# Attention and a SoLU layer on one core: another order of the calls in the attention step of TensorE, VectorE, ScalarE and GpSimd

### Which function is being tuned?

```python
def _attn_ref(q, k, v):                      # q, k, v: (4, 8, 1152, 64) fp32
    q_pool = q.reshape(B, H, S // 2, 2, D).mean(axis=3)
    scores = scale * np.matmul(q_pool, k.transpose(0, 1, 3, 2))
    scores = scores - np.max(scores, axis=-1, keepdims=True)
    attn = np.exp(scores)
    attn = attn / (np.sum(attn, axis=-1, keepdims=True) + 1e-09)
    return np.matmul(attn, v)

def _moe_ref(x, w_in, w_out, g_ln):          # x: (2304, 512), w_in: (512, 1024), w_out: (1024, 512)
    h = x @ w_in
    e = np.exp(h - np.max(h, axis=-1, keepdims=True))
    solu = h * (e / (np.sum(e, axis=-1, keepdims=True) + 1e-09))
    mu = np.mean(solu, axis=-1, keepdims=True)
    var = np.mean((solu - mu) ** 2, axis=-1, keepdims=True)
    return ((solu - mu) / np.sqrt(var + 1e-06) * g_ln) @ w_out
```

### What does the change do?

Only the order of the calls inside `step` is changed, on four engines (the loads' queue, the fifth, is as it was); no call is added or left out, and no helper, buffer or wait is changed. On TensorE the second and third query transposes stand earlier among the scores, the first-pass scores 9 to 11 are spread between other calls, the values are weighed in other groups, and `bound_v` stands behind the last scores. On VectorE `row_vmax` stands behind the first-pass tile 8 in place of tile 10, `finish_max` ahead of `low_part(n, 2)`, and `low_part(n, 6)` ahead of tile 3 of head n + 2. On ScalarE the second `place_q` stands ahead of `exp_high(n, 1)`, and `place_k` calls move by one or two places. On all four `begin_projections` moves too; it does nothing but in the last heads.

```diff
--- before.py
+++ after.py
@@ -463,12 +463,12 @@
                 split_v(n)
                 split_k(n + 3)
                 low_part(n, 0)
+                begin_projections(n + 1, 0)
+                begin_projections(n, 2)
                 low_part(n, 1)
                 if n.j % 2 == 1:
                     split_q(n + 3)
-                begin_projections(n + 1, 0)
                 low_part(n, 2)
-                begin_projections(n, 2)
 
             attention(pool, step)
 
@@ -576,14 +576,14 @@
 
             def step(n):
 
-                begin_projections(n, 0)
                 if n.j % 2 == 0:
                     place_q(n + 2, 0)
                 exp_high(n, 0)
                 exp_full(n, 0)
-                exp_high(n, 1)
+                begin_projections(n, 0)
                 if n.j % 2 == 0:
                     place_q(n + 2, 1)
+                exp_high(n, 1)
                 begin_projections(n, 2)
                 exp_full(n, 1)
                 if n.j % 2 == 0:
@@ -593,16 +593,16 @@
                 exp_high(n, 3)
                 exp_full(n, 3)
                 begin_projections(n, 1)
-                place_k(n + 2, 0)
                 exp_high(n, 4)
                 exp_full(n, 4)
+                place_k(n + 2, 0)
                 exp_high(n, 5)
                 exp_full(n, 5)
                 exp_high(n, 6)
                 exp_full(n, 6)
                 exp_high(n, 7)
+                exp_full(n, 7)
                 place_k(n + 2, 1)
-                exp_full(n, 7)
                 exp_high(n, 8)
                 place_k(n + 2, 2)
                 exp_full(n, 8)
@@ -792,34 +792,34 @@
 
             def step(n):
 
+                low_part(n - 1, 8)
+                reduce_scores(n + 1, 7)
+                reduce_scores(n + 1, 8)
+                row_vmax(n + 1)
                 begin_projections(n, 3)
-                low_part(n - 1, 8)
+                reduce_scores(n + 1, 9)
                 begin_projections(n, 5)
                 begin_projections(n, 4)
-                reduce_scores(n + 1, 7)
-                reduce_scores(n + 1, 8)
-                reduce_scores(n + 1, 9)
                 reduce_scores(n + 1, 10)
-                row_vmax(n + 1)
                 reduce_scores(n + 1, 11)
                 low_part(n, 0)
                 reduce_scores(n + 1, 12)
                 reduce_scores(n + 1, 13)
                 reduce_scores(n + 1, 14)
+                finish_max(n + 1)
+                begin_projections(n, 1)
                 low_part(n, 2)
-                finish_max(n + 1)
                 reduce_scores(n + 2, 0)
-                begin_projections(n, 1)
                 reduce_scores(n + 2, 1)
                 low_part(n, 5)
                 reduce_scores(n + 2, 2)
+                low_part(n, 6)
                 reduce_scores(n + 2, 3)
+                reduce_scores(n + 2, 4)
                 begin_projections(n, 2)
-                low_part(n, 6)
-                reduce_scores(n + 2, 4)
-                begin_projections(n + 1, 0)
                 scale_of_v(n + 1)
                 normalize(n - 1)
+                begin_projections(n + 1, 0)
                 reduce_scores(n + 2, 5)
                 reduce_scores(n + 2, 6)
 
@@ -1001,67 +1001,67 @@
 
             def step(n):
 
-                score(n, 0)
-                begin_projections(n - 1, 1)
                 score_for_max(n + 1, 6)
                 if n.j % 2 == 0:
                     turn_q(n + 2, 0)
+                score(n, 0)
+                begin_projections(n - 1, 1)
+                score(n, 1)
                 score_for_max(n + 1, 7)
-                score(n, 1)
                 begin_projections(n, 3)
+                if n.j % 2 == 0:
+                    turn_q(n + 2, 1)
                 score(n, 2)
-                score(n, 3)
                 begin_projections(n - 1, 2)
                 score_for_max(n + 1, 8)
                 weigh_values(n - 1, 0)
                 weigh_values(n - 1, 1)
+                score(n, 3)
                 score_for_max(n + 1, 9)
-                score_for_max(n + 1, 10)
+                weigh_values(n - 1, 2)
                 score(n, 4)
                 if n.j % 2 == 0:
-                    turn_q(n + 2, 1)
+                    turn_q(n + 2, 2)
+                score_for_max(n + 1, 10)
                 score(n, 5)
-                if n.j % 2 == 0:
-                    turn_q(n + 2, 2)
-                weigh_values(n - 1, 2)
+                score_for_max(n + 1, 11)
                 score(n, 6)
-                score_for_max(n + 1, 11)
-                score_for_max(n + 1, 12)
                 score(n, 7)
                 weigh_values(n - 1, 3)
                 weigh_values(n - 1, 4)
                 weigh_values(n - 1, 5)
+                turn_k(n + 2, 0)
+                score_for_max(n + 1, 12)
                 score_for_max(n + 1, 13)
+                weigh_values(n - 1, 6)
                 score(n, 8)
-                turn_k(n + 2, 0)
+                score_for_max(n + 1, 14)
                 score(n, 9)
-                score_for_max(n + 1, 14)
-                weigh_values(n - 1, 6)
+                weigh_values(n - 1, 7)
                 score(n, 10)
                 score(n, 11)
-                weigh_values(n - 1, 7)
+                weigh_values(n - 1, 8)
+                weigh_values(n - 1, 9)
+                score(n, 12)
                 score_for_max(n + 2, 0)
                 score_for_max(n + 2, 1)
-                score(n, 12)
+                begin_projections(n + 1, 0)
+                weigh_values(n - 1, 10)
                 score(n, 13)
-                weigh_values(n - 1, 8)
-                begin_projections(n + 1, 0)
+                score(n, 14)
                 score_for_max(n + 2, 2)
-                score(n, 14)
+                weigh_values(n - 1, 11)
                 score(n, 15)
                 score_for_max(n + 2, 3)
-                weigh_values(n - 1, 9)
+                weigh_values(n - 1, 12)
                 turn_k(n + 2, 1)
-                weigh_values(n - 1, 10)
-                weigh_values(n - 1, 11)
                 score_for_max(n + 2, 4)
-                weigh_values(n - 1, 12)
                 weigh_values(n - 1, 13)
                 weigh_values(n - 1, 14)
-                bound_v(n + 1)
                 score(n, 16)
                 score(n, 17)
                 score_for_max(n + 2, 5)
+                bound_v(n + 1)
                 turn_k(n + 2, 2)
 
             attention(pe, step)
```

### Where does the old version spend its time?

How to read it: one execution, slowest core, us unless ns; L and a number is a source line. 1 busy time by engine, 2 the same in 40 slices (tenths; PEclk the granted TensorE clock), 3 DMA queues, 4 the chain that set the end, 5 groups by cost and what they waited for, 6 DMA issues and landing times.

```text
span 788.0 us, 21264 instructions
## 1 busy us (share of the span) xinstructions
PE 704.4 (89%) x7496; PEld 604.4 (77%) x7496; DVE 605.7 (77%) x1106; ACT 492.4 (62%) x892; POOL 433.8 (55%) x375
## 2 busy tenths in 40 slices
PE   3889898889999989999899899958899999999996
PEld 2568787877878878878788787857788888888885
DVE  5688988889889889898898998857756565655552
ACT  3388788877887888878878888754423222232321
POOL 2577978779788797797887977634010100100000
PEclk9999999999999999999999999987999999999998
DMA  4332233222432243223322322231110101001011
GB/s 150 90 106 64 77 88 108 81 60 75 113 82 75 60 105 105 60 75 92 103 75 60 101 64 47 47 108 48 62 27 15 27 13 27 21 19 27 13 27 27
DMA packets 41796, 51.68 MB, mean 66 GB/s; under 512 B 24672, under 2 KB 24672, under 8 KB 41760
## 3 DMA queue, kind: packets, MB, share of 16 engines
q1 hardware_dynamic: 41760, 51.18, 24.9%
HBM read 32.51 MB, written 4.72 MB: 47 GB/s over the span
## 4 chain that ended last, share of the span: by engine, by line
PE 58%; DVE 19%; issue 13%; DMA 4%; ACT 3%; SPq 2%; DVEq 1%; ACTq 0%; POOLq 0%; POOL 0%
PE h_ps L978 12%; PE y_ps L1099 11%; DVE chunk_max L675 9%; PE smax_ps L903 8%; PE st_ps L923 6%; PE st_ps L924 5%; DVE p_low L696 5%; PE pv_ps L946 4%; PE pv_ps L948 3%; PE pv_ps L947 3%; PE zt_ps L1079 2%; SPq L295 2%; DMA qT_low<-neg_max 1%; ACT qT_high L518 1%; PE tr_ps L883 1%
## 5 line engine op out<-in xcount | busy, mean ns | idle before, releaser
L675 DVE TENSOR_REDUCE chunk_max<-smax_ps 128x1 f32<-128x384 f32 (+1 forms) x480 | 248.1, 547 | 50.5 <-PE smax_ps L903 48.3
L531 ACT ACTIVATE p_high<-st_ps 128x576 f16<-128x576 f32 x288 | 190.8, 663 | 85.1 <-PE st_ps L924 82.0
L424 POOL TENSOR_TENSOR p_low<-p_pool,p_high 128x576 f16<-128x576 f32 x128 | 187.4, 1469 | 92.5 <-ACT p_pool L551 92.2
L903 PE MATMUL smax_ps<-kT_both,qT_high 128*128 128x384 f32 (+1 forms) x480 | 169.6, 386 | 28.6 <-DVE chunk_max L675 21.6
L923 PE MATMUL st_ps<-qT_high,kT_both 128*128 128x288 f32 x576 | 182.0, 327 | 4.9 <-DMA qT_low<-neg_max 3.6
L946 PE MATMUL pv_ps<-v_parts,p_high 128*128 128x65 f16 x1440 | 165.3, 196 | 16.5 <-DVE p_low L696 16.5
L696 DVE TENSOR_TENSOR p_low<-p_dve,p_high 128x576 f16<-128x576 f32 x160 | 173.1, 1083 | 3.6 <-ACT p_dve L551 3.6
L924 PE MATMUL st_ps<-qT_low,kT_one 128*128 128x288 f32 x576 | 164.8, 297 | 0.0
L946 PEld LDWEIGHTS pv_ps<-v_parts,p_high 128*128 128x128 f16 x1440 | 131.3, 99 | 41.8 <-DVE p_low L696 16.8
L947 PE MATMUL pv_ps<-v_parts,p_high 128*128 128x64 f16 x1440 | 162.8, 194 | 0.0
L948 PE MATMUL pv_ps<-v_parts,p_low 128*128 128x65 f16 x1440 | 161.9, 195 | 0.0
(11 more groups left out here) (84 smaller groups left out, 1153.3 us busy)
## 6 DMA issues: line engine op xcount, KB each, us to landing
k_raw<-in_k SPq DMA_DIRECT2D x32, 288.0 KB, 3.5
q_raw<-in_q SPq DMA_DIRECT2D x16, 576.0 KB, 4.0
v_raw<-in_v SPq DMA_DIRECT2D x32, 288.0 KB, 3.4
kT_one<-kT_both SPq DMA_DIRECT2D x32, 288.0 KB, 4.2
out<-y_sb SPq DMA_DIRECT2D x36, 128.0 KB, 2.3
qT_high<-qT_high SPq DMA_DIRECT2D x15, 288.0 KB, 3.1
qT_low<-neg_max SPq DMA_DIRECT2D x128, 0.5 KB, 2.0
w_in_raw<-in_w_in SPq DMA_DIRECT2D x1, 2048.0 KB, 7.8
```

Of the source, the lines that this page charges most:

```text
L424: nc.gpsimd.tensor_tensor(weights_of(p_low, r, t), p_pool[:, s, :], weights_of(p_high, r, t), ALU.subtract).then_inc(pool_low, 1)
L531: nc.scalar.activation(weights_of(p_high, r, t).rearrange("p (g c) -> p g c", g=2), scores_of(n, t), ACT.Exp, scale=SM_SCALE)
L675: nc.vector.reduce_max(chunk_max[0:rows, m.j % 2, j, c:c + 1], smax_ps[(NCH * QT * m.j + o) % 2][0:rows, 0:CW], AX.X).then_inc(smax_reduce ...
L903: nc.tensor.matmul(smax_ps[(NCH * QT * m.j + o) % 2][0:rows, 0:CW], qT_high[:, m.j % UH, j * P:j * P + rows], kT_both[:, m.j % 2, c * CW:( ...
```

### How long did it take before?

| what | value |
|---|---|
| median of 3 runs | 788.34 us (788.19 to 789.58) |
| the profiled execution's own time, and its span | 789.8 us, 788.0 us |
| busy share of the span: TensorE (PE), VectorE (DVE), ScalarE (ACT), GpSimd (POOL) | 89%, 77%, 62%, 55% |
| busy in the stretch from 240 to 400 us, inside the attention: PE, DVE, ACT, POOL | 146.3, 144.1, 132.3, 132.6 of 160 us |
| TensorE's mean granted clock | 0.987 of full speed |

### What was predicted before the run?

The prediction took VectorE to pace the attention; per pair -1.0 - 0.5 + 0.8 + 0.2 = about -0.5 us, over some 15 pairs -7.5 us, thus 781 us, range 770 to 792.

### Did it help?

Run time went up by 4.6%.

The changed kernel took 826.12 us (median of 4 runs, 816.64 to 826.72) against 788.27 us (also 4 runs), so 37.9 us slower, where 781 us was forecast. The ratio taken over all runs is 1.0455, 95% interval 1.0376 to 1.0534; the two medians alone give 1.048. The run of 816.64 us had a mean granted clock of 0.985, the other three 0.970 to 0.972. The profiled execution took 826.3 us, span 824.5 us.

What follows compares the result with a forecast made beforehand.

Steps and rivals of the forecast that it cites:

- bound_v comes later, which costs up to 0.2 us a step: Attention, TensorE's bound_v: called close to when VectorE asks for it, costing up to 0.2 us a step.
- VectorE paces the pair, so what shortens a head must come out of its waits or its own instructions: Attention, odd and even step, 31.7 us: VectorE sets the pace, idle for first-pass scores only 2.5 us.
- The gain at the query transposes: Second and third query transposes: emptying their bank earlier returns about 1.0 us of VectorE's 1.55 us wait per pair.
- the 1.55 us wait of VectorE: Even step, ahead of first-pass tile 11: VectorE's largest wait, of which about 1.0 us was expected back.
- the expected 7.5 us: Whole attention: net gain of about 0.5 us a pair over some 15 pairs, 7.5 us in all.
- Another order moves VectorE's low parts under GpSimd's instructions: Attention: one more low part per pair at 1.83 instead of 0.75 us, 16 us, giving 797 us; slower had chance 0.23.
- the low parts are not touched in size: VectorE's low parts: size unchanged, 0.75 us alone and 1.83 us in the odd step where GpSimd is busy.

### Why was the prediction wrong?

**The main cause.** The changed kernel is 37.9 us slower mainly because `bound_v` stands behind the last two scores and a first-pass tile on TensorE. `bound_v` is a small matmul from whose result VectorE makes the scale of a head's values; GpSimd then scales and splits these values (`split_v`). With `bound_v` alone put back the kernel takes 792.06 in place of 826.12 us; with `score(n, 3)` put back too (score 3, the second half of the second key tile, which the change moved behind the first values), 788.07 us, the time of the kernel before. It works through a loop over two engines that closes once a step. The chain of waits of the changed kernel, from one bound_v to the next (start, length, the piece that sets the time):

```profile
307.61 0.05 PE pv_ps L962
307.68 0.17 DVE v_unscale L714
...
308.57 0.07 DVE x_all L731
...
309.46 0.53 DVE chunk_max L675
309.99 1.76 DVE p_low L696
311.75 0.31 issue
312.06 0.20 PE pv_ps L946
...
324.27 0.17 PE smax_ps L903
324.44 0.05 PE pv_ps L962
324.51 0.17 DVE v_unscale L714
```

Read from the top: bound_v (L962) lets VectorE take the scale of v, normalize (x_all), reduce two tiles and do the last low part of the head before (the fp16 remainder of its key tile 8); only then may TensorE weigh the first values (L946), and behind these stand, in program order, all of its calls up to the next bound_v. That is 312.06 - 307.61 = 4.5 us on VectorE's side and 324.44 - 312.06 = 12.4 us on TensorE's, 16.8 us; a head took 17.06 us in the mean. This is an even step. The odd step behind it (to 342.08 us, 17.6 us) begins in the same way, but its chain goes back to VectorE at 336.74 us, whose low parts are long there beside GpSimd's work, and returns to TensorE for the last 0.4 us. Calls that stand on TensorE between the first values and bound_v are part of this loop. The change put four more pieces there (score 3, scores 16 and 17 and the first-pass tile 5) and took one out in even steps, the second query transpose.

**Why it costs so much: a lost race of 0.03 us.** With bound_v late GpSimd nearly always waits for the scale (31 of 32 heads; 2 before, 15 with bound_v back), so its subtraction on v starts at a set distance behind the scale, as VectorE's last low part does: 2.00 us against 2.03 in the step shown here, 1.94 against 2.01 in the next. Timeline of GpSimd and of VectorE in the kernel before, then in the changed kernel:

```profile
303.76 0.75 POOL L410 TENSOR_SCALAR v_scaled<-v_raw,v_scale 128x576 f32<-128x576 f32 x1
304.48 0.75 POOL L411 TENSOR_SCALAR v_parts<-v_raw,v_scale 128x576 f16<-128x576 f32 x1
305.32 1.78 POOL L413 TENSOR_TENSOR v_parts<-v_scaled,v_parts 128x576 f16<-128x576 f32 x1
...
305.23 0.76 DVE L696 TENSOR_TENSOR p_low<-p_dve,p_high 128x576 f16<-128x576 f32 x1
```

```profile
308.33 0.75 POOL L410 TENSOR_SCALAR v_scaled<-v_raw,v_scale 128x576 f32<-128x576 f32 x1 [0.54 <-DVE v_scale L717]
309.06 0.74 POOL L411 TENSOR_SCALAR v_parts<-v_raw,v_scale 128x576 f16<-128x576 f32 x1
309.88 1.25 POOL L413 TENSOR_TENSOR v_parts<-v_scaled,v_parts 128x576 f16<-128x576 f32 x1
...
309.91 1.84 DVE L696 TENSOR_TENSOR p_low<-p_dve,p_high 128x576 f16<-128x576 f32 x1
```

Before, VectorE began 0.09 us ahead: its low part took 0.76 us, and GpSimd's subtraction paid with 1.78 us. After, GpSimd began 0.03 us ahead: it took 1.25 us and VectorE paid with 1.84 us, 1.08 us more, inside the loop. Over the whole trace that subtraction's rows, before and then after, tell the same (ns: least, median, longest):

```profile
L413 POOL TENSOR_TENSOR v_parts<-v_scaled,v_parts x32: 1245/1764/1795, 32.1 to 536.5; 128x576 f16<-128x576 f32 x32
```

```profile
L413 POOL TENSOR_TENSOR v_parts<-v_scaled,v_parts x32: 1232/1247/1867, 32.5 to 563.9; 128x576 f16<-128x576 f32 x32
```

When GpSimd was made to wait for the low part, all calls staying in the changed order, the kernel took 800.09 us: 26.0 of the 37.9 us go with losing this race. A long low part alone doesn't make the kernel slower than before: with bound_v and score 3 both back it is still long in 12 of 27 heads, and the kernel takes 788.07 us. The Trainium skill, "SBUF — State Buffer", section "Who interferes with whom", says that a VectorE instruction with two SBUF inputs contends with a GpSimd instruction that reads SBUF, and that the order of issue decides who blocks; the trace agrees, 0.76 and 1.78 us one way round, 1.84 and 1.25 the other.

**TensorE's clock is part of that price.** Behind some of the waits at the head of a step the granted clock was lower, which the kernel before doesn't show inside the attention. Engines by stretch of the changed kernel (busy time and instructions of PE, PEld, DVE, ACT and POOL; then the granted clock):

```profile
148.00:150.00 2.00, 0.90 (x4) 0.65 (x4) 2.00 (x4) 1.09 (x3) 1.92 (x3) 1.00 0.00 0
150.00:152.00 2.00, 1.10 (x19) 1.13 (x20) 2.00 (x4) 0.00 (x0) 1.92 (x3) 0.51 0.43 112
152.00:154.00 2.00, 2.00 (x16) 1.67 (x16) 0.81 (x2) 1.19 (x2) 0.70 (x2) 0.50 0.69 192
```

TensorE stood for half of the first two stretches; from the second on the granted clock was 0.5 of full speed, 1.2 GHz, with 16 matmuls in the 2 us of the third. Not every such wait did this: from 326 to 330 us TensorE was busy for 0.91 and 1.26 of two times 2 us, and the clock stayed at 1.00. From 240 to 400 us the mean granted clock was 0.97, against 1.00 in the kernel before and in the one where GpSimd waits for the low part. The one run at a mean clock of 0.985 took 816.64 us, the three at 0.970 to 0.972 about 826: some 9.5 us. Two runs of that last kernel also had 0.985, and took 800.32 and 801.33 us. So at the same mean clock some 16 of the 26.0 us are left, by an estimate that rests on a single run of the changed kernel.

**Point by point.**

- "bound_v comes later, which costs up to 0.2 us a step": this step failed. It was priced as a wait of VectorE at one call. That wait itself grew nearly as priced, from 1.7 to 8.4 us over the trace, 0.22 us a head, but the place of the call is worth 34.1 us in the changed order, 1.1 us a head, because of what its result releases: on GpSimd the subtraction that wins the race, and a low part later TensorE's values, whose wait rose from 16.5 to 39.0 us (rows below, before and then after). In the old order the price was too small as well, and there for the wait itself: with bound_v alone moved in the kernel before, the kernel took 16.8 us more (0.54 us a head), and VectorE stood 15.9 us for bound_v.

```profile
PE pv_ps L946 <- DVE p_low L696: 16.5, 9, 11.0
...
DVE v_unscale L714 <- PE pv_ps L962: 1.7, 7, 0.3
```

```profile
PE pv_ps L946 <- DVE p_low L696: 39.0, 28, 9.6
...
DVE v_unscale L714 <- PE pv_ps L962: 8.4, 20, 0.5
```

- "VectorE paces the pair, so what shortens a head must come out of its waits or its own instructions": too simple. VectorE's waits for first-pass scores changed little, 48.3 us over the trace before and 52.5 after, and the time rose by 37.9 us. In the changed kernel the step is set by a loop that runs over both engines.
- The gain at the query transposes: the mechanism was right. TensorE's wait for ScalarE there fell from 1.0 to 0.3 us in a pair, and the 1.55 us wait of VectorE went. But with the two costly calls put back and this part of the change kept, the kernel takes 788.07 us, a ratio of 0.9986 (0.9966 to 1.0006) to the kernel before: the expected 7.5 us aren't there. VectorE's waits for scores are then 43.6 us, 4.7 less than before, but ScalarE's wait for scores is 95.8 us against 82.0, and the last low part is long in 12 of 27 heads against 1 of 28; which of these takes the gain was not tested.
- "Another order moves VectorE's low parts under GpSimd's instructions", the rival to the forecast, priced at 16 us (one more long one in each pair) and 797 us: the right rival, and near in VectorE's own time. The low parts together took 187.2 us in place of 173.1, 14.1 us more. What it missed is the place: the one that grew, in 23 of 25 heads, is the one that TensorE waits for. The forecast itself had put this at nothing ("the low parts are not touched in size").
- Not in the prediction at all: score 3 behind the first values. With that call alone put back the kernel took 813.24 us, 12.9 us less. While TensorE waited for the low part, ScalarE had exponentials for one key tile only, and stood 2.85 us:

```profile
329.83 0.65 ACT L531 ACTIVATE p_high<-st_ps 128x576 f16<-128x576 f32 x1 [2.85 <-PE st_ps L924]
```

### What carries over to other kernels?

Before a small call is moved behind larger ones, follow what its result releases until the chain comes back to the engine that issued it: here a call of 0.17 us moved by about 0.8 us of TensorE's work (323.66 to 324.44 us in the changed kernel) was worth 34.1 us over 32 heads, because it stood in a loop that closes once a step. Where two engines that block each other start within a tenth of a microsecond, settle who goes first with a wait on the one that has time to spare; that alone gave 26.0 us here, in a kernel where the loser stood in the loop. And an instruction made shorter gives back only what isn't waited for next to it: the low part made short by putting a reduction behind it gave 8.9 us, since TensorE then waited for the reduction.

### What did the runs show of the hardware?

Two subtractions with both inputs in SBUF, one on VectorE and one on GpSimd, hardly shared the time in which they overlapped: the one that started second ran longer by most of what was left of the first, even where it started 0.03 us later (VectorE 1.84 us in place of 0.76, with 1.22 us of GpSimd's left; GpSimd 1.78 in place of 1.25, with 0.67 us of VectorE's left). GpSimd paid less when it was second (0.5 us) than VectorE (1.1 us). Where VectorE was second, GpSimd's next instruction paid too: its first copy of the keys took 1.17 us there, and 0.67 us where VectorE had been first:

```profile
311.10 1.17 POOL L375 TENSOR_SCALAR k_parts<-k_raw 128x576 fp32r<-128x576 f32 x1
```
